# VectorE takes the low parts of the present tile ahead of the maximum of the tile two steps on, in each step of the attention loop

### Which function is being tuned?

```python
mask = q_assign[:, :, :, None] == k_assign[:, :, None, :]
scores = scale * np.matmul(q, k.transpose(0, 1, 3, 2))
scores = np.where(mask, scores, -1000000000.0)
scores = scores - np.max(scores, axis=-1, keepdims=True)
attn = np.exp(scores)
attn = attn / (np.sum(attn, axis=-1, keepdims=True) + 1e-09)
return np.matmul(attn, v).astype(np.float32)
# ... then x + low-rank mix, two-layer MLP, and a gated convolution MLP on the result
```

### What was edited?

In each of the six steps of a period on VectorE, the call of `max_tile(n + 2)` moves from in front of `mark_best` and `low_probs(n)` to behind them. The calls before the loop, and the orders of TensorE and ScalarE, stay as they are.

```diff
                     if prep and j == 6:
                         choose_rank(h + 2)
-                    if not (last and j > 3):
-                        max_tile(n + 2, i + 2)
                     if prep and j == 4:
                         mark_best(h + 2)
                     if not (last and j > 5):
                         low_probs(n, i, NT // 2 * h + j // 2, 0)
                         low_probs(n, i, NT // 2 * h + j // 2, 1)
+                    if not (last and j > 3):
+                        max_tile(n + 2, i + 2)
                     if prep and j == 3:
                         add_sims(h + 2, par)
                         find_best(h + 2)
```

### What does the profiler show before the change?

How to read it: one execution, slowest core, us unless ns; L and a number is a source line. 1 busy time by engine, 2 the same in 40 slices (tenths; PEclk the granted TensorE clock), 3 DMA queues, 4 the chain that set the end, 5 groups by cost and what they waited for, 6 DMA issues and landing times.

```text
span 667.1 us, 12944 instructions
## 1 busy us (share of the span) xinstructions
PE 652.9 (98%) x4234; PEld 611.7 (92%) x4234; DVE 467.0 (70%) x814; ACT 415.5 (62%) x875; POOL 280.4 (42%) x329
## 2 busy tenths in 40 slices
PE   8899999999999999989999999999999999999998
PEld 8799999999999998979999899999999999999986
DVE  6799999999999986874334745445433478867565
ACT  6688888888888787744444443455444456556554
POOL 4455666555566302275455435777753200000000
PEclk9899999999999999999999999999999999999999
DMA  5655555456653320012212221212221122222422
GB/s 156 163 127 145 139 124 124 120 139 151 146 142 101 89 95 33 17 63 64 63 64 64 65 79 47 80 61 84 78 64 33 48 64 64 64 64 64 127 80 94
DMA packets 36238, 59.85 MB, mean 90 GB/s; under 512 B 7968, under 2 KB 14336, under 8 KB 36192
## 3 DMA queue, kind: packets, MB, share of 16 engines
q1 hardware_dynamic: 35968, 59.03, 32.0%
q10 hardware_dynamic: 224, 0.23, 0.1%
HBM read 36.72 MB, written 4.62 MB: 62 GB/s over the span
## 4 chain that ended last, share of the span: by engine, by line
PE 85%; DVE 7%; DMA 3%; issue 2%; ACT 2%; SPq 1%; POOL 0%; DVEq 0%; ACTq 0%
PE psum L1657 19%; PE psum L1627 14%; PE psum L1552 10%; PE psum L1518 10%; PE psum L1530 9%; PE psum L1592 9%; PE psum L1675 7%; PE psum L1493 3%; DMA rawA<-in_moe_w_in 2%; PE psum L1697 2%; PE psum L1563 2%; DVE k_A L1357 1%; DVE neg_max L1115 1%; DVE x L1320 1%; DVE probs L1320 1%
## 5 line engine op out<-in xcount | busy, mean ns | idle before, releaser
L1126 DVE TENSOR_TENSOR probs_T_lo<-psum,probs_T_hi 128x384 fp32r<-128x384 f32 x192 | 97.6, 550 | 7.5 <-ACT probs_T_hi L737 7.5
L1115 DVE TENSOR_REDUCE neg_max<-psum 128x1 f32<-128x768 f32 x96 | 91.4, 953 | 9.8 <-PE psum L1518 6.6
L727 ACT ACTIVATE probs<-psum,neg_max 128x768 f32<-128x768 f32 x96 | 87.7, 913 | 3.2 <-DVE neg_max L1115 2.5
L1530 PE MATMUL psum<-identity,probs 128*128 128x128 f32 x576 | 79.8, 275 | 1.1 <-DVE probs_T_lo L1126 1.0
L1552 PE MATMUL psum<-probs_T_hi,v_parts 128*128 128x256 f32 x288 | 80.1, 307 | 0.0
L660 POOL TENSOR_TENSOR k_B<-rawB,q_B 128x512 fp32r<-128x512 f32 x32 | 42.2, 1318 | 76.2 <-ACT q_B L810 76.2
L1552 PE MATMUL psum<-probs_T_lo,v_parts 128*128 128x256 f32 x288 | 73.2, 283 | 0.0
L1518 PE MATMUL psum<-k_A,q_A 128*128 128x512 f32 x192 | 69.9, 367 | 2.6 <-issue 2.2
L1530 PEld LDWEIGHTS psum<-identity,probs 128*128 128x128 f32 x576 | 66.0, 141 | 2.1 <-issue 1.7
L737 ACT CAST probs_T_hi<-psum 128x384 fp32r<-128x384 f32 x96 | 46.1, 480 | 25.1 <-PE psum L1530 24.2
L1518 PE MATMUL psum<-k_B,q_B 80*128 80x512 f32 x192 | 60.7, 340 | 0.2 <-DVE k_B L1226 0.2
(11 more groups left out here) (213 smaller groups left out, 1836.6 us busy)
## 6 DMA issues: line engine op xcount, KB each, us to landing
rawB<-in_moe_w_ch SPq DMA_DIRECT2D x32, 256.0 KB, 2.7
k_A<-qk_hi SPq DMA_DIRECT2D x30, 192.0 KB, 4.3
rawA<-in_moe_w_ch SPq DMA_DIRECT2D x16, 256.0 KB, 3.2
qk_raw<-in_moe_w_ch SPq DMA_DIRECT2D x16, 256.0 KB, 3.2
rawA<-in_moe_w_in SPq DMA_DIRECT2D x16, 256.0 KB, 3.1
rawB<-in_moe_w_out SPq DMA_DIRECT2D x16, 256.0 KB, 2.7
qk_raw<-in_q SPq DMA_DIRECT2D x16, 192.0 KB, 3.2
v_raw<-in_v SPq DMA_DIRECT2D x16, 192.0 KB, 2.4
```

The lines of the kernel that those rows point to most:

```text
L727: nc.scalar.activation(probs[s][:], psum[:, s * 2 * BANK:s * 2 * BANK + S], ACT.Exp, bias=neg_max[:, i % 4:i % 4 + 1], scale=1.0, accum_ou ...
L1115: nc.vector.tensor_reduce(neg_max[:, i % 4:i % 4 + 1], psum[:, s:s + S], AX.X, ALU.max, negate=True).then_inc(maxed, 1)
L1126: nc.vector.tensor_tensor(lo[:, t0:t1, cols], bank(b, (t1 - t0) * P).rearrange("p (t n) -> p t n", n=P), hi[:, t0:t1, cols].bitcast(F32), ...
L1530: last = nc.tensor.transpose(psum[:, at:at + P], probs[i % 2][:, t * P:(t + 1) * P], identity[:])
```

### How fast was the old version?

| | |
|---|---|
| median of 3 runs | 671.36 us (669.6 to 674.83) |
| profiled execution | 668.93 us, span 667.1 us |
| TensorE busy | 652.9 us, 98% of the span |
| VectorE busy | 467.0 us, 70% |
| ScalarE busy | 415.5 us, 62% |
| GpSimd busy | 280.4 us, 42% |
| granted TensorE clock, mean | 0.997 |

### What was predicted before the run?

The prediction took a closed ScalarE-VectorE chain to bound the attention loop: 3.37 us a step, about 22 us a head with copies and split against 14.6; less overlap, 7.2 us for about 15.2 heads, some 110 us. Forecast 781 us, 752 to 812.

### Did it help?

Run time went up by 15.6%.

| | before | after |
|---|---|---|
| median | 671.87 us (669.6 to 674.83, 4 runs) | 776.45 us (775.97 to 777.48, 4 runs) |
| ratio to before | | 1.156, 95% interval 1.151 to 1.160 |
| profiled span | 667.1 us | 775.7 us |
| granted TensorE clock, mean | 0.997 | 0.985 |

The account below looks back on a forecast made before the run.

Parts of the forecast that it names:

- a loop between ScalarE and VectorE: Attention loop: high parts, low parts, maximum, exponential and next high parts become one chain, 3.37 us a step, 20.2 a head.
- four links: Attention step: first high part 0.48 us, low parts 1.01, maximum to exponential 0.99, exponential to ScalarE's next instruction 0.89.
- some overlap by guess: Attention head: some of about 22 us against 14.6 overlaps at the hand-offs, so 7.2 us more a head.
- 110 us forecast: Attention loop: 7.2 us more for each of about 15.2 heads, some 110 us.
- TensorE's 2.4 us of work a step: Attention loop: TensorE's work of a step, about 2.4 us, fits inside the chain.
- room above the range for a lower clock: TensorE: should longer gaps lower its granted clock, the time would lie above 752 to 812 us.
- The way to the other side: Rival, attention loop: transposes' banks freed up to 0.95 us earlier, near 668 us; within 1% 0.02, faster by over 1% 0.02.

Follow-up runs that it names:

- half of the change: Against the changed kernel, VectorE takes the first low part, then the maximum, then the second low part in each step; 734.69 us in one run.

### Why was the prediction right?

The prediction said that the move removes no work but closes a loop between ScalarE and VectorE, summed that loop link by link, and forecast 781 us. The kernel took 776.45 us, 1.156 times the time before, and the loop runs as that sum said.

- **The main cause.** It is the closed chain: high parts of tile n on ScalarE, low parts and then the maximum of tile n + 2 on VectorE, the exponential on ScalarE, and only then the high parts of tile n + 1. A step without other work on ScalarE lasts the sum of these, 3.32 us, where the mean step before was 2.43 us; a head takes 21.78 us instead of 14.6. The exponentials' wait for the maximum rose from 2.5 to 143.7 us, and the low parts' wait for the high parts from 7.5 to 120.4 us. Taking a link of 0.47 us out of the chain (the second low part put back behind the maximum) gave 734.69 us, 41.8 us less, where 91 such links, one for each step of the loop with a maximum, are 43 us. Making the maximum 0.40 us shorter gave 742.36 us, 34.1 us less; the same cut in the kernel before the change gave a ratio of 0.999.
- **The two orders.** Each engine works through its own list, and what runs side by side is decided by how the two lists face each other. The Trainium skill, page "Trainium Architecture — The Big Picture", section "Inside one NeuronCore", says that every engine has its own instruction stream, and that the engines run in parallel and meet only at semaphores. The trace agrees: the move left the work as it was, and the exponential then waited 92 times for the maximum, at most 1.7 us each, with 91 changed steps.
- **The terms of the sum.** The prediction added up four links from the trace before: first high part 0.48 us and low parts 1.01 by the times shown for them, maximum to exponential 0.99 and exponential to the next instruction 0.89 from start to start, 3.37 us. The trace after has, from start to start, 0.50, 0.94, 0.98 and 0.90: 3.32 us. The head was put at about 22 us with its copies and split, and the prediction took off some overlap by guess, to 7.2 us more a head. The head took 21.78 us, and that is 7.2 us more: by starts the links, the copies (0.34 us each) and the split (0.85) are a little shorter than the times that had been added up. That the guess met it to a tenth is luck. The 110 us forecast for about 15.2 heads measured as 106.6 us from the first exponential to the last; the last heads, with no next head to split, took 20.9 us each.
- **TensorE.** The prediction said that TensorE's 2.4 us of work a step fit inside the chain. They do: with the change ScalarE's high parts waited 2.6 us in all for transposes, and VectorE's maximum 0.8 us for scores, so neither engine was held up by TensorE. TensorE waited for them: 32.6 us for ScalarE's copies of weighted rows, 9.7 us for exponentials, and some 20 us for VectorE's sums of two product parts (10.3 and 9.5 us). With half of the change undone its transposes waited 44.9 us for the low parts, and the kernel was still 41.8 us faster.
- **The granted clock.** The prediction left room above the range for a lower clock. It did fall, but the length of a head shows no cost of it. Over 60 to 330 us it was granted 0.97 of full speed, with TensorE idle a fifth of that time, against 1.00 over 60 to 225 us in the kernel before. Not all of it is the 2.4 GHz level: from 162 to 165 us the granted clock was 0.50, the 1.2 GHz level. But the head with this stretch, at 0.92, is as long as the next one at 1.00, 21.78 us:

```profile
145.22:167.00 21.78, 17.72 (x114) 15.21 (x112) 14.03 (x28) 12.36 (x29) 8.67 (x11) 0.92 0.38 90
162.00:165.00 3.00, 3.00 (x16) 3.00 (x15) 1.65 (x5) 2.51 (x6) 0.59 (x1) 0.50 1.04 224
167.00:188.78 21.78, 17.71 (x123) 14.76 (x122) 14.06 (x28) 12.37 (x30) 8.70 (x11) 1.00 0.35 92
```

(From and to in us, length, then busy us of TensorE's matmuls, its weight loads, VectorE, ScalarE and GpSimd with their counts, the granted clock, and the share and GB/s of the DMA. The two heads run from an exponential to the sixth behind it; all ten heads from 58 to 276 us last 21.77 or 21.78 us.)
- **The way to the other side.** The prediction's rival was a kernel near 668 us: the low parts would free the PSUM banks of the transposes earlier, and TensorE's short waits would go, if the exponential still found its maximum in time. The transposes' waits for the low parts were 1.0 us in all before, so there was next to nothing to win, and the exponential did not find it. With the exponential moved one tile later on ScalarE (and transposes ahead of scores on TensorE) and VectorE's changed order kept, the exponentials waited 1.0 us for the maximum and the kernel took 713.56 us. So 63 of the 105 us went without touching VectorE's order, which therefore does not cost them by itself. What the other 42 us hang on is open: that order has a new wait of TensorE's transposes for exponentials, 29.7 us, and one step of a head stands at 4.69 us (3.29 before), in which ScalarE waits 1.86 us for products of TensorE.

Of the busy shares alone a reader would still blame TensorE: its matmuls are busy 90% of the span after the change, and 217 of 270 us in the loop (60 to 330 us). The Trainium skill, page "Perfetto Trace Analysis", section "Identifying the Most-Contended Engine", says that this share is a poor measure of how near TensorE is to its roofline, and names the arithmetic rate and the share of the weight loads in its place. The trace agrees on the weight loads: in the same 270 us the weight loads are busy 182 us (68%), against 159 of 165 us (96%) over 60 to 225 us in the kernel before.

### What carries over to other kernels?

When two in-order engines hand tiles to each other, write the two orders beside each other and follow the waits round once: if every operation of a step waits for the one before it, and the next step for the last, the step costs the sum of all links, however idle the engines are. A look-ahead counted in tiles doesn't prevent that: here the maximum was taken for a tile two steps on. What kept the chain open before was that VectorE began its step with the operation that ScalarE waits for, and only then took the one that itself waits for ScalarE. To learn whether an operation is a link, shorten it and see how much comes back: here 0.37 of 0.40 us a step on the chain, and nothing off it.

### What did the runs show of the hardware?

The maximum over 768 columns of PSUM takes 0.95 us and over 384 columns 0.55 us, so 384 columns more cost 0.40 us. An estimate from these two sizes, if the time grows evenly, is that some 0.15 us don't depend on the columns.

Operations that follow each other on VectorE start closer together than the times shown for them. With half of the change a low part of 0.56 us is followed 0.47 us later by the maximum:

```profile
180.62 0.56 DVE L1126 TENSOR_TENSOR probs_T_lo<-psum,probs_T_hi 128x384 fp32r<-128x384 f32 x1 [0.63 <-ACT probs_T_hi L737]
181.09 0.95 DVE L1115 TENSOR_REDUCE neg_max<-psum 128x1 f32<-128x768 f32 x1
```

So a link of a chain within one engine is shorter than the time shown for the instruction, and the sum goes by starts: the 1.01 us that the prediction took for the pair of low parts was 0.07 us too much, since the maximum starts 0.94 us after the first of them.
